# Logits of half a batch with three token tiles side by side in the array's columns, one transpose behind them, and another order of the first output tiles

**Profile.** How to read it: one execution, slowest core, us unless ns; L and a number is a source line. 1 busy time by engine, 2 the same in 40 slices (tenths; PEclk the granted TensorE clock), 3 DMA queues, 4 the chain that set the end, 5 groups by cost and what they waited for, 6 DMA issues and landing times.

```text
span 1018.4 us, 18013 instructions
## 1 busy us (share of the span) xinstructions
PE 1001.5 (98%) x7031; PEld 948.4 (93%) x7031; DVE 355.9 (35%) x777; ACT 290.0 (28%) x610; POOL 123.1 (12%) x147
## 2 busy tenths in 40 slices
PE   8999999999999999999999999999999999999995
PEld 6889999999999999999999999999999999999853
DVE  6565646556543222222222222222222222222333
ACT  5543443443413311111133111111322222222323
POOL 3541221122101400000023000000320000000000
PEclk9999999999999999999999999999999999999998
DMA  9753333432304210000003000000030005011685
GB/s 187 188 101 70 71 73 67 90 67 58 78 13 136 79 47 0 0 0 0 1 1 124 0 0 0 0 0 0 0 124 2 1 1 186 0 62 62 243 315 187
DMA packets 131186, 67.05 MB, mean 66 GB/s; under 512 B 106928, under 2 KB 126896, under 8 KB 131120
## 3 DMA queue, kind: packets, MB, share of 16 engines
q1 hardware_dynamic: 126480, 63.87, 22.7%
q10 hardware_dynamic: 4640, 2.31, 0.8%
HBM read 56.72 MB, written 4.72 MB: 60 GB/s over the span
## 4 chain that ended last, share of the span: by engine, by line
PE 93%; SPq 2%; DVE 1%; DMA 1%; ACT 1%; issue 0%; POOL 0%; DVEq 0%; ACTq 0%
PE ph L1704 14%; PE po L1723 13%; PE po L1725 13%; PE po L1724 13%; PE ph L1706 13%; PE ph L1705 13%; PE pair L1652 2%; PE pc L1680 2%; PE pc L1686 1%; PE pair L1662 1%; PE ph L1942 1%; PE po L1957 1%; PE pair L1634 1%; PE pair L1786 1%; PE pair L1638 1%; DMA raw<-in_moe_w_dram 1%
## 5 line engine op out<-in xcount | busy, mean ns | idle before, releaser
L1313 DVE SCALAR_TENSOR_TENSOR h_lo<-ph,h_hi 128x384 fp32r<-128x384 f32 x256 | 142.5, 557 | 504.8 <-ACT h_hi L1035 503.7
L1035 ACT ACTIVATE h_hi<-ph 128x384 fp32r<-128x384 f32 x256 | 126.0, 492 | 510.1 <-PE ph L1706 510.1
L1704 PE MATMUL ph<-xT,w_hi 128*128 128x384 f32 (+1 forms) x768 | 263.8, 344 | 0.5 <-POOL w_lo L707 0.3
L1723 PE MATMUL po<-w_hi,h_hi 128*128 128x384 f32 x768 | 260.1, 339 | 0.1
L1706 PE MATMUL ph<-xT,w_lo 128*128 128x384 f32 (+1 forms) x768 | 257.4, 335 | 0.0
L1725 PE MATMUL po<-w_hi,h_lo 128*128 128x384 f32 x768 | 257.2, 335 | 0.0
L1705 PE MATMUL ph<-xT,w_hi 128*128 128x384 f32 (+1 forms) x768 | 257.2, 335 | 0.0
L1724 PE MATMUL po<-w_lo,h_hi 128*128 128x384 f32 x768 | 257.0, 335 | 0.0
L1704 PEld LDWEIGHTS ph<-xT,w_hi 128*128 128x128 f32 x768 | 144.3, 188 | 8.8 <-issue 8.0
L1723 PEld LDWEIGHTS po<-w_hi,h_hi 128*128 128x128 f32 x768 | 144.3, 188 | 2.3 <-issue 1.5
L1705 PEld LDWEIGHTS ph<-xT,w_hi 128*128 128x128 f32 x768 | 144.4, 188 | 0.0
(11 more groups left out here) (296 smaller groups left out, 759.0 us busy)
## 6 DMA issues: line engine op xcount, KB each, us to landing
v<-in_moe_w_dram SPq DMA_DIRECT2D x12, 1536.0 KB, 8.9
raw<-in_moe_w_dram SPq DMA_DIRECT2D x6, 1536.0 KB, 8.6
q_in<-in_q_dram SPq DMA_DIRECT2D x48, 96.0 KB, 2.7
v_in<-in_v_dram SPq DMA_DIRECT2D x48, 96.0 KB, 2.6
k_in<-in_k_dram SPq DMA_DIRECT2D x47, 96.0 KB, 2.6
f_in<-in_f_logit_dram SPq DMA_DIRECT2D x43, 96.0 KB, 2.6
x_raw<-yT SPq DMA_DIRECT2D x46, 72.0 KB, 2.2
v<-in_moe_w_dram SPq DMA_DIRECT2D x6, 512.0 KB, 4.7
```

Of the source, the lines that this page charges most:

```text
L1035: a.activation(h_hi[:, f % 2, :], ph[f % 2][:, 0:BLK], ACT.Relu).then_inc(h_hi_done, 1)
L1313: d.scalar_tensor_tensor(out=h_lo[:, f % 2, :], in0=ph[f % 2][:, 0:BLK], scalar=0.0, in1=h_hi[:, f % 2, :].bitcast(F32), op0=ALU.max, op1= ...
L1704: t.matmul(bank, wh, xh, start=(kk == 0), stop=False, skip_group_check=True)
L1723: t.matmul(bank, hh, w2_hi[:, f, :], start=(f == 0), stop=False, skip_group_check=True)
```

**Starting point.**

| what | before |
|---|---|
| time, median of 3 runs | 1019.7 us (1019.06 to 1020.26) |
| profiled execution, its own time | 1020.11 us |
| its span in the profile | 1018.4 us |
| PE busy | 1001.5 us (98%) |
| DVE, ACT, POOL busy | 355.9, 290.0, 123.1 us |
| chain that ended last | PE 93%, SPq 2%, DVE, DMA and ACT 1% each |
| HBM written | 4.72 MB |

**Reference program.**

```python
N, D, E, F = (3072, 384, 8, 1024)       # third layer; 8 experts with 4 slots each, 32 slots
logits = x @ phi                        # x 3072x384, phi 384x32
d = softmax over the tokens (axis 0) of logits
slot_input = d.T @ x                    # 32x384
slot_out = relu(slot_input[e] @ w1[e]) @ w2[e]   # for each expert e, its 4 slots
c = softmax over the slots (axis 1) of logits
out = c @ slot_out                      # 3072x384
```

**Change tried.** The logits of a half were three products, one for each third of the 384 features, each over all 384 tokens and each in its own 32 columns of the array; the three partial results lay on 96 partitions, and three products with a stack of identity matrices (`fold`) added and turned them. Now they are nine products of 128 tokens: each of the three tiles has its own 32 columns, the thirds are added in PSUM, and one transpose turns the 96 x 128 result. `bST` is a view of one PSUM bank, and so is `bSY`. ScalarE's copy between the two shrinks from 96x384 to 96x128. At the end, tile 3 is made right after tiles 0 to 2 instead of after tiles 4 to 7, the folded slots (`s_hi`, `s_lo`) come from another bank, and tiles 2 and 5 change their place in the two evicting engines' lists, as tile 3 does in the order of the stores.

```diff
-    logitT = small("logitT", [KT * SLOTS, BLK])
+    logitT = small("logitT", [BT * SLOTS, P])
...
-        MADE = [0, 1, 2, 4, 5, 6, 7, 3] + list(range(8, NT))
-        PE_TILE = {i: PE_PICK + 1 + n for n, i in enumerate(MADE)}
-        ACT_TILES = [1, 2] + list(range(4, NT, 2))
-        DVE_TILES = [0, 5, 3] + list(range(7, NT, 2))
+        PE_TILE = [PE_PICK + 1 + i for i in range(NT)]
+        ACT_TILES = [1, 3] + list(range(4, NT, 2))
+        DVE_TILES = [0, 2] + list(range(5, NT, 2))
...
-        OUT_TILES = [(0, 1), (1, 2), (2, 3), (4, 6), (3, 4), (6, 8), (8, 10)] + [(i, min(i + 4, NT)) for i in range(10, NT, 4)]
+        OUT_TILES = [(0, 1), (1, 2), (2, 3), (3, 4), (4, 6), (6, 8), (8, 10)] + [(i, min(i + 4, NT)) for i in range(10, NT, 4)]
...
-                    a.activation(logitT[:], bST[0:KT * SLOTS, 0:BLK], ACT.Copy).then_inc(lt_taken, 1)
+                    a.activation(logitT[:], bST[0:BT * SLOTS, 0:P], ACT.Copy).then_inc(lt_taken, 1)
...
-                if i == 5:
+                if i == 2:
                     dve.wait_ge(act_c, A_S)
-                    n = step(d.tensor_tensor(s_lo[:], po[2][:, 0:DM], s_hi[:].bitcast(F32), ALU.subtract))
+                    n = step(d.tensor_tensor(s_lo[:], bST[:, 0:DM], s_hi[:].bitcast(F32), ALU.subtract))
...
                     for kk in range(KT):
-                        mm = t.matmul(bST[kk * SLOTS:(kk + 1) * SLOTS, 0:BLK], phi_sb[:, kk, :], x2T[:, kk, :],
-                                      start=True, stop=True)
+                        for s in range(BT):
+                            mm = t.matmul(bST[s * SLOTS:(s + 1) * SLOTS, 0:P], phi_sb[:, kk, :], x2T[:, kk, s * P:(s + 1) * P],
+                                          start=(kk == 0), stop=(kk == KT - 1))
...
-                    for s in range(BT):
-                        mm = t.matmul(bSY[:, s * SLOTS:(s + 1) * SLOTS], logitT[:, s * P:(s + 1) * P],
-                                      fold[0:KT * SLOTS, 0:SLOTS], start=True, stop=True)
-                    mm.then_inc(l_filled, 1)
+                    t.transpose(bSY[:, 0:BT * SLOTS], logitT[:], ident[0:BT * SLOTS, 0:BT * SLOTS]).then_inc(l_filled, 1)
...
-            t.matmul(po[2][:, 0:DM], fold_r[:], so_hi[:], start=True, stop=False)
+            t.matmul(bST[:, 0:DM], fold_r[:], so_hi[:], start=True, stop=False)
...
-            for i in range(1, DIRECT - 1):
+            for i in range(1, DIRECT):
...
-            pe.wait_ge(act_c, A_S)
+            pe.wait_ge(dve_c, D_S)
...
-                    if i == DIRECT and n == 2:
-                        pe.wait_ge(dve_c, D_S)
...
-                if i == DIRECT:
-                    for n in range(3):
-                        mm = direct(DIRECT - 1, n)
-                    assert step(mm) == PE_TILE[DIRECT - 1]
```

More of the change, by code:

```diff
@@ L1158, in _ @@
             act.wait_ge(pe_c, PE_PICK)
-            a.activation(s_hi[:], po[2][:, 0:DM], ACT.Copy).then_inc(act_c, 1)
+            a.activation(s_hi[:], bST[:, 0:DM], ACT.Copy).then_inc(act_c, 1)
             for i in ACT_TILES:
@@ L1990, in _ @@
             direct(0, 1)
-            t.matmul(po[2][:, 0:DM], fold_r[:], so_hi[:], start=True, stop=False)
+            t.matmul(bST[:, 0:DM], fold_r[:], so_hi[:], start=True, stop=False)
             pe.wait_ge(dve_c, D_SO)
-            assert step(t.matmul(po[2][:, 0:DM], fold_r[:], so_lo[:], start=False, stop=True)) == PE_PICK
+            assert step(t.matmul(bST[:, 0:DM], fold_r[:], so_lo[:], start=False, stop=True)) == PE_PICK
             assert step(direct(0, 2)) == PE_TILE[0]
-            for i in range(1, DIRECT - 1):
+            for i in range(1, DIRECT):
                 for n in range(3):
```

**Estimate beforehand.** TensorE was taken to bound the last expert and the stores, at about 370 GB/s, the end. 1019.7 - 3.5 (turning) + 0.5 (logits) - 0.1 (end) = 1016.6 us, range 1015.2 to 1018.5 us.

**Outcome.** New time over old: 0.9977, so close to no change.

| what | before | after |
|---|---|---|
| time, median of 18 runs | 1019.7 us | 1017.32 us (1016.24 to 1018.82) |
| ratio | 1 | 0.9977, 95% interval 0.997 to 0.9984 |
| profiled execution, its own time | 1020.11 us | 1016.71 us |
| its span | 1018.4 us | 1015.0 us |
| from the first logits to the experts' result | 210.51 us | 206.59 us |

The kernel became 2.4 us faster, with an interval of 1.6 to 3.1 us. The last two lines of the table are worked out from the traces: the first logits of a half start at 790.47 and 789.78 us, ScalarE takes the experts' result (`so_hi`) at 1000.98 and 996.37 us, and the rest goes to the end of the span. So the first of these two stretches became 3.9 us shorter and the second 1.2 us longer. What lies ahead of the first logits differs by 0.7 us, in code that the change does not touch.

The account below looks back on a forecast made before the run.

Parts of the forecast that it names:

- What bounds the kernel: In the last expert TensorE's products run without a gap, so time in a half's logits counts in full, seven times.
- The turning: In each half of the last expert, one transpose instead of the fold saves 0.5 us, 3.5 us in seven halves.
- The logits: In each half of the last expert, six rounds of 128 columns replace two of 384, adding 0.07 us, 0.5 us in all.
- the strongest way to the other side: Loads of 32-column weights, 0.11 us each, do not hide: 0.6 us more a half, 4.5 us in all, kernel at 1020.6 us.
- The end: At the closing stores, tile 3 is ready about 1 us earlier, but stores drain at their own rate: 0.1 us saved.

**Why the prediction was nearly right in time, and where it was wrong.**

The measured outcome, 2.4 us faster (1.6 to 3.1), is the sum of two effects. TensorE's stream in the last expert became 3.9 us shorter, because one transpose took the place of six short float32 instructions in each of seven halves. And the end became 1.2 us longer, because the program of TensorE grew and a 16 KB piece of program was then fetched while the output was stored. 3.9 - 1.2 = 2.7 us lies within the measured interval. The forecast was 1016.6 us with a range of 1015.2 to 1018.5; measured were 1017.32 us. That it came so near is in part luck: it expected 0.4 us too little from the turning and put 0.4 us too much on the logits, and these 0.8 us offset a good part of the 1.3 us that it missed at the end.

**What bounds the kernel.** The forecast said that time taken from TensorE's stream in the last expert is gained in full. It is: from the first logits of a half to the experts' result the stretch fell from 210.5 to 206.6 us, and it was 206.6 us in each of the three kernels that had the new logits.

**The turning.** The forecast took 0.5 us a half, 3.5 us in all, from a lone transpose's share in a set of three. Measured: 0.84 us for the fold, 0.28 us for the transpose, counted from the start of each to the second product behind it. 0.56 us a half, 3.9 us in seven. The old way had to load 96x128 weights six times for products of only 32 columns. In the trace of before these six loads fill 0.81 us without a gap, which points to them as what set its pace; no run isolated it. The transpose needs one load.

```profile
794.33 0.81 PEld L1805 LDWEIGHTS pair<-fold,logitT 96*128 96x128 f32 x6
```

The Trainium skill, "TensorE: Matmul & The Clock Gate", Part 4, gives some 275 ns for a transpose of 128x128 in one kernel's context; the trace agrees, with a mean of 272 ns for the kernel's float32 transposes of 128x128 in the stretch around the first half, and 247 ns for the new one of 96x128.

**The logits.** The forecast added 0.07 us a half for weight loads that might not hide behind 128 columns, and named the case in which none hides (0.6 us a half, the kernel at 1020.6 us) as the strongest way to the other side. Neither came: 18 instructions in three column groups took 1.07 us where six took 1.05, so the sum was 0.14 us and not 0.5. (0.6 us in each of seven halves is 4.2 us and not the 4.5 us that it used; that way would have ended at 1020.3 us.)

**The end, which is the step that failed.** The forecast gave it -0.1 us, on the ground that the first stores come as before and then drain at their own rate. As to the new order of the tiles that holds within the noise: alone it came out at a ratio of 0.9998 (0.9989 to 1.0007). The forecast also had the whole output drain while no engine works; in the trace of before VectorE still fills the output until 1011.2 us, 7.2 us ahead of the end, so its one window at the end stood for the second half of the drain only. But from the experts' result to the end the changed kernel took 18.6 us instead of 17.4. The forecast looked at the order of the instructions and not at their number. Each half's code has 14 TensorE instructions more (36 for the nine products and 2 for the transpose, against 12 and 12 before, a weight load and a product each), and that code stands five times in the program: 70 more. It shifts where the program is cut into pieces. One piece fell among the stores, and a tail of stores at about one DMA engine's rate, 27 GB/s after some 370, then went on for 1.35 us. This was tried from both sides. 70 instructions that only wait, put into TensorE's program in the kernel before, brought the tail about (18.7 us from the experts' result to the end), and 186 of them in the changed kernel, 256 together with the 70 of the change, took it away (17.5 us).

The Trainium skill, "Runtime: NRT & Kernel Launch", section "Instruction fetch mechanics", says that a sequencer refills its buffer in blocks of 16 KiB, 256 instructions, by a DMA queue of its own, and that the cost of crossing such a border is mostly hidden. On the size of the pieces the traces agree: 0.66 MB in 40 of them, and a shift of 256 instructions brought the old end back. Hidden it was not here, where the piece fell among the stores that end the kernel: 1.2 us of 1017.

**What stays open.** Why the extra piece starts where it does is not explained: some 11 us behind the experts' result in two of the three kernels, 7 us in the third. That TensorE's program is the one fetched is inferred from its being the only one whose length was changed; no view names the engine. That the late DMA engine is the one that carried the piece is inferred from the rate of the tail. The size of the tail is not explained either: with the whole change, and with the 70 waits in the kernel before, its slices add up to 32 KB, twice the piece. With the new logits and the old order of the end they add up to 14 KB, and there a pause of 0.35 us in the stores came on top, behind a store that took 1.14 us to be issued instead of 0.37. And no kernel was run that kept the short stream, avoided the piece, and paid nothing at the start, so the 1.2 us are shown in six profiled executions and not as a gain in the measured time.

**What to carry to other kernels.**

Where a stream of products bounds the kernel, count the weight loads of the small ones: six float32 instructions of 32 columns took 0.84 us here, about as long as their six loads, and one transpose of gathered rows took their place in 0.28 us. Splitting long products into short ones in separate column groups was nearly free here (1.07 us against 1.05), where the columns streamed stayed the same. And when code grows in a kernel whose end is a drain of stores, look in the trace at the instruction queue during the drain and at the last slices of the DMA's rate: a tail at one engine's rate (27 GB/s here) is a sign that one engine had something else to carry.

**What the runs showed of the hardware beyond that.**

- A wait on a count that has long been reached is not free on TensorE. With 186 instructions of two waits each, 15.3 us passed between the warm-up products and the first product, some 80 ns each. With 70 of them the first product started at 8.84 us and with 186 at 21.46 us, which makes 109 ns for each of the 116 between.
- After such a gap the products ran at the lower of the clock's two levels, 1.2 GHz and not 2.4: in the kernel with 70 more instructions TensorE had nothing to do for 3.6 us behind the warm-up, and the pairs of products behind it lasted 0.85 us instead of 0.49, at a granted clock of 0.50 between 9 and 14 us. The kernel with only the new order of the end showed the same 0.85 us in its first products in one execution, without any waits added and with a granted clock of 1.00 in the records, and its first logits came at 791.3 instead of 790.5 us. Such a start may be part of why single executions of one kernel differ by a microsecond or two; no run isolated it.
- Eighteen products of 128 columns with their 18 loads of 32-column weights kept up with six products of 384 columns (1.07 and 1.05 us).
